# Loading the first top-1 rows ahead of the third raw weight chunk, turning them one step later, and placing the first h buffer 384 bytes further up

## The chip, the cores and the metric

The kernel runs on one core of a Trainium2 chip. A run's time is the device time of one execution in microseconds (us). The kernel before took 1204.45 us in the median of 3 runs (1203.0 to 1206.32). The profiled execution took 1203.51 us, and its trace has a span of 1201.9 us. Names of engines: PE is TensorE's matmul, PEld its weight load (of the stationary operand, the left one of a matmul), DVE is VectorE, ACT is ScalarE, POOL is GpSimd, and SP is SyncE, which here only issues DMAs. A name with a q (SPq, ACTq, POOLq) is that engine's queue of DMA issues and register work.

## What is computed

The reference runs three layers after one another on 4 sequences of 576 tokens, in float32:

```
x = attention(q, k, v)                       # 8 heads of 64, causal window of 128, ALiBi
x = top1_moe(x, w_gate, w1[8], w2[8])        # D 512, F 1024, each token to its best expert
out = sum_e p_e * (relu(x @ w1[e]) @ w2[e])  # 4 dense experts, shares p from domain_probs
```

In the top-1 layer a token's logits against w_gate pick one of 8 experts, and its result is scaled by the softmax weight of that expert. Each of these products is formed from high and low parts of both factors (hi x hi, hi x lo, lo x hi), so every product of a 128x512 tile stands three times on PE.

## The kernel before

**Attention.** The work runs in 80 steps ("duos": two heads, one tile of up to 128 query rows; 16 head pairs of 5 tiles). The PE program interleaves, in step j, the scores of duo j, the turning (transposing) of the probabilities of duo j-2 (`turn_probs`), the product with v of duo j-4 (`pv`, L1630), and the turning back of duo j-5 together with its gate logits (`back`, L1646). After step 79 only the lagging parts are left: `pv` and `back` of the last duos. Each engine works its own list in order; semaphores tie the lists together.

**From attention to the top-1 layer.** As each of the 4 sequences (batches) is done, DVE ranks its tokens by expert, and POOL scatters its rows into a DRAM table `xs_dram`, sorted by expert (`scatter`, L636, five indirect DMAs a batch). After the second batch DVE chooses the expert that has most rows so far as the first one. Its first two tiles of 128 rows (EARLY = 2) therefore can be computed before the last batch is ranked. SP loads their rows from `xs_dram` (L499, tile `x_rows`) as soon as three batches have been scattered (semaphore `scattered`), and their AUX columns beside them (L500). PE turns the rows (`turn_rows`, L1662), ACT rounds the turned rows to the high part (`x_high`, L896), DVE takes the low part (`xt_low`, L1211), and PE starts `up(0)`, 24 matmuls of 128x512 (L1701) in two halves, with `rank(3)` of the last batch between the halves.

**Weights of the top-1 experts.** An expert has 4 chunks of 1 MB. Each is loaded twice: by a DMA of POOL's queue that rounds to the high part (`load_hi`), and by a DMA of SP's queue as raw float32 (`load_raw`, L464) into one of two buffers. The low part is raw minus high. For the first expert POOL makes it for chunks 0 and 1 (`split`, L647), and DVE for chunks 2 and 3 (`split_down`, L1413). `load_raw(c)` with c >= 2 waits for `split_done >= c - 1`, because chunk c takes the buffer of chunk c - 2.

**Top-1 tiles and the dense layer.** 21 tiles follow (20 stand in a loop or written out after the first): `up` (L1701), `down` (L1717), turning of h (L1728) and of the next rows (L1662). Then 48 units of the dense layer, u = 0 to 47: `up2(u)` is 42 matmuls of 128x384 (L1803), `down2(u)` is 36 matmuls of 128x512 (L1860), six for each of six tiles t of 128 tokens. In `down2` the stationary operand is a 512-byte piece of a row of the h buffers, `Hh[b][:, f, t*128:(t+1)*128]` or the same piece of `Hl[b]`, with b = u % 2; the moving operand is `W2h[b]` or `W2l[b]`. So even units use the first pair of h buffers (h2_hi0, h2_lo0), odd units the second (h2_hi1, h2_lo1). PE's order is up2(0), up2(1), down2(0), up2(2), down2(1), and so on.

**Places in SBUF.** Everything is placed by hand. A region `rows` of 41600 bytes per partition ends where `misc` begins. h2_hi1 stands 20480 bytes behind the start of `rows` (behind `out_sums`), h2_hi0 at the start of `misc`, thus 41600 - 20480 = 21120 bytes behind h2_hi1. Each of the four h buffers has 6144 bytes (12 x 512). W2h[0] and W2h[1] are 65536 bytes apart. Behind h2_lo0 in `misc` come ident (the identity with which PE turns), share_token and the route tables. The lines that matter here:

```python
rows = region(RT * XW * 4)                       # 20 * 520 * 4 = 41600
zeros = nc.alloc_sbuf_tensor_at("zeros", [P, XW], F32, offset=misc[0])
x0_raw = nc.alloc_sbuf_tensor_at("x2_first_raw", [P, KC, 4, HALF_T], F32, offset=misc[0])
Hh = [place("h2_hi0", [P, 2, 2 * HALF_T], F32R, misc), hh1]
...
if j == TURN_EARLY:
    turn_rows(0)
```

Of the kernel before, what the change touches and what calls it, by code (L numbers as in the profile page):

```python
# [18 lines left out]
P = 128  # L19
# [46 lines left out]
DUOS = STEPS // 2  # L66
# [16 lines left out]
def build(nc, qk, v_in, w_gate, weights, probs, out):  # L83
# [3 lines left out]
    with ExitStack() as ctx:  # L87
# [8 lines left out]
        def place(name, shape, dt, cursor):  # L96

            size = 4
            for n in shape[1:]:
                size *= n  # L100
            at = cursor[0]
            cursor[0] += (size + 31) // 32 * 32
            assert cursor[0] <= cursor[1], (name, cursor)
            return nc.alloc_sbuf_tensor_at(name, shape, dt, offset=at)
# [11 lines left out]
        misc = [top[0], nc.sbuf_usable_end]  # L116
# [100 lines left out]

        zeros = nc.alloc_sbuf_tensor_at("zeros", [P, XW], F32, offset=misc[0])
        x0_raw = nc.alloc_sbuf_tensor_at("x2_first_raw", [P, KC, 4, HALF_T], F32, offset=misc[0])
        Hh = [place("h2_hi0", [P, 2, 2 * HALF_T], F32R, misc), hh1]  # L220
        Hl = [place("h2_lo0", [P, 2, 2 * HALF_T], F32R, misc), hl1]
        ident = place("ident", [P, P], F32, misc)
# [121 lines left out]
        HI_AFTER = {12: (0,), 14: (1, 2), 15: (3,)}  # L344
        ZERO_AFTER = 2
        RAW_AFTER = NP - 3
        TURN_EARLY = DUOS + 2
        WARM_FIRST = 5
        WARM_SECOND = 5
        PIECES = [(1, 0), (1, 1), (0, 0), (0, 1)]  # L350
# [11 lines left out]
        def hi_buffer(n):  # L362
            return (n + 2) % 3
# [81 lines left out]
        def _(sp):  # L445
# [14 lines left out]
            def load_raw(c, expert):  # L460

                if c >= 2:
                    sp.wait_ge(split_done, c - 1)
                sp.dma_start(raw[:, c % 2, :],  # L464
                             weights[:, bass.ds((expert * CHUNKS + c % CHUNKS) * CHUNK, CHUNK)]).then_inc(raw_in[c % 2], 16)
# [10 lines left out]
            for n in range(2, NP):  # L476
# [11 lines left out]
                if n == RAW_AFTER:  # L488
                    sp.wait_ge(chosen, 1)
                    first = sp.value_load(tab_p[0:1, 0:1], min_val=0, max_val=E1 - 1)  # L490
                    second = sp.value_load(tab_p[0:1, 1:2], min_val=0, max_val=E1 - 1)
                    apart(sp)
                if RAW_AFTER <= n < RAW_AFTER + 2:
                    load_raw(n - RAW_AFTER, first)
            load_raw(2, first)

            sp.wait_ge(scattered, 16 * QT * (B - 1))
            for i in range(EARLY):
                sp.dma_start(xr_sb[:, i, :], xs_dram[bass.ds(first * CAP + i * P, P), 0:D]).then_inc(early_in[i], 16)  # L499
                sp.dma_start(ys_dram[i * P:(i + 1) * P, D:XW],  # L500
                             xs_dram[bass.ds(first * CAP + i * P, P), D:XW]).then_inc(early_aux, 16)
            load_raw(3, first)
            load_raw(4, second)
            sp.wait_ge(xrows_in, 16)
# [46 lines left out]
        def _(pool):  # L551
# [164 lines left out]
            with pool.Fori(2, E1 // 2) as j:  # L716
                for odd in range(2):
                    stream(j * 2 + odd, odd, False)

            _, down_end = last_uses(E1 - 2)  # L720
            pool.wait_ge(tiles_done, down_end)
            pool.sem_inc(slot0_free, 1)
# [131 lines left out]
        def _(act):  # L854
# [39 lines left out]
            def x_high(i):  # L894
                act.wait_ge(xt_turned, i + 1)
                a.copy(xh_sb[:].rearrange("p c t -> p (c t)"), ps[:, x_bank(i), :]).then_inc(xt_hi, 1)  # L896

            for j in range(DUOS + LAGS):
# [11 lines left out]
                if j % QT >= QT - 2 and ACT_CASTS <= n < NP:  # L910
# [3 lines left out]
                    a.copy(qkh[:, hi_buffer(n), 1, h], qk_sb[:, n % 2, 1, h]).then_inc(k_cast, 1)  # L914
                if j == TURN_EARLY + 1:
                    x_high(0)
# [190 lines left out]
        def _(dve):  # L1107
# [101 lines left out]
            def xt_low(i):  # L1209
                dve.wait_ge(xt_hi, i + 1)  # L1210
                v.tensor_tensor(xl_sb[:].rearrange("p c t -> p (c t)"), ps[:, x_bank(i), :],  # L1211
                                xh_sb[:].rearrange("p c t -> p (c t)").bitcast(F32), ALU.subtract).then_inc(xt_lo, 1)
# [31 lines left out]
            def share():  # L1244

                dve.wait_ge(probs_in, 16)
                dve.wait_ge(consts, CONSTS)
                link(v.tensor_reduce(dps[:, 0, :], dp_sb[:], AX.X, ALU.add))
                link(v.tensor_scalar(dps[:, 1, :], dps[:, 0, :], 1e-9, None, ALU.add))
                link(v.reciprocal(dps[:, 0, :], dps[:, 1, :]))  # L1250
                v.tensor_tensor(pn_sb[:], dp_sb[:], dps[:, 0, :].unsqueeze(2).broadcast_to([P, RT, E2]),
                                ALU.mult).then_inc(shares, 1)
                link(v.tensor_scalar(tt[:, 3, :], i_row, float(P), None, ALU.mult))
# [104 lines left out]
            for j in range(DUOS + LAGS):  # L1358
# [31 lines left out]
                if j == SHARE_AT:  # L1390
                    share()
                if j == TURN_EARLY + 1:
                    xt_low(0)
# [185 lines left out]
        def _(pe):  # L1579
# [26 lines left out]
            def turn_probs(j):  # L1606
                pe.wait_ge(probs_ready, j + 1)
                pe.wait_ge(turned_copied, j + 1)
                t = j % QT
                m = ROWS[t]  # L1610
                for hd in range(2):
                    for i, (_, c, w) in enumerate(key_blocks(t)):
                        at = hd * turned_width(t) + i * m
                        last = turn(ps[0:w, 2 + j % BANKS, at:at + m],  # L1614
                                    sp_sb[0:m, (2 * j + hd) % (2 * SOFT_DUOS), c:c + w], ident[0:m, 0:m])
                last.then_inc(probs_turned, 1)

            def pv(j):
                pe.wait_ge(turned_copied, j + 1 + BANKS)
                n, t = divmod(j, QT)  # L1620
                m = ROWS[t]
                if t == 0:
                    pe.wait_ge(v_loaded[n % 2], (n // 2 + 1) * 16)
                if j >= BANKS:
                    pe.wait_ge(heads_copied, j - BANKS + 1)
                blocks = key_blocks(t)
                for i, (kb, _, w) in enumerate(blocks):
                    for hd in range(2):
                        c0, v0 = hd * turned_width(t) + i * m, (kb * 2 + hd) * DH
                        last = mm(ps[hd * DH:(hd + 1) * DH, 4 + j % BANKS, 0:m], v_sb[0:w, n % 2, v0:v0 + DH],  # L1630
                                  pt_sb[0:w, j % SOFT_DUOS, c0:c0 + m], start=(i == 0), stop=(i == len(blocks) - 1))
                last.then_inc(pv_done, 1)
# [16 lines left out]
            def rank(b):  # L1649
                pe.wait_ge(onehot_made, b + 1)  # L1650
                pe.wait_ge(heads_normed, 2 + 2 * min(NP, b * PAIRS + PAIRS + 1))
                oh, n = onehot[:].rearrange("p t e -> p (t e)"), QT * E1
                mm(ps[:, 7, RANKS_AT:RANKS_AT + n], upper[:], oh, start=True, stop=True)
                mm(ps[:, 7, RANKS_AT + n:RANKS_AT + 2 * n], ones[:], oh, start=True, stop=True).then_inc(ranks_done, 1)

            def turn_rows(i):
                if isinstance(i, int) and i < EARLY:
                    pe.wait_ge(early_in[i], 16)
                else:
                    pe.wait_ge(xrows_in, (i + (1 - EARLY)) * 16)  # L1660
                for c in range(DC):
                    last = turn(ps[:, x_bank(i), c * P:(c + 1) * P], xr_sb[:, x_buffer(i), c * P:(c + 1) * P], ident[:])  # L1662
                last.then_inc(xt_turned, 1)
# [3 lines left out]
            for j in range(DUOS + LAGS):  # L1667
# [8 lines left out]
                for b in batch_due(j, 6):  # L1676
                    pe.wait_ge(consts, CONSTS)
                    rank(b)
                if j == TURN_EARLY:
                    turn_rows(0)  # L1680
# [243 lines left out]
```

## Time and profile before

| | us |
|---|---|
| median of 3 runs | 1204.45 (1203.0 to 1206.32) |
| profiled execution | 1203.51 |
| its span | 1201.9 |
| PE busy in the span | 1173.3 (98%) |
| attention and routing, until up(0) starts | 0 to 170.7 |
| top-1 tiles | 170.7 to 438 |
| dense units | 438 to 1191 |

PE is the engine that is busy nearly all the time, and the chain of waits that ended last lies on it for 91% of the span. The granted clock of PE is full (2.4 GHz) but for two places in the page's 40 slices of 30 us: the start and the slice that begins at 150 us. There the top-1 layer begins.

### The profile page before, as it was taken

Reading aid. Unit: us, or ns where it says so; the run is one execution under the profiler, and the core shown is the slowest. Engines: PE = TensorE matmul, PEld = TensorE weight load, DVE = VectorE, ACT = ScalarE, POOL = GpSimd, SP = SyncE. Lnnn points to the kernel's source line nnn. Section 1 sums busy time; section 2 is a strip of 40 time slices with the busy share of each in tenths; the row PEclk is TensorE's granted clock in tenths of the full one; section 3 lists DMA queues with packets and bytes.
Section 4 is the critical chain, followed back from the end, with each engine's and each line's share of the span. In section 5 each row is a group of like instructions: output and inputs, shape, how many; then the busy total and the mean of one; then the engine's idle time right before and its main releaser. Section 6 shows DMA issues by size and latency. Waiting matters only on the chain.

```text
span 1201.9 us, 19315 instructions
## 1 busy us (share of the span) xinstructions
PE 1173.3 (98%) x6456; PEld 1022.9 (85%) x6457; DVE 702.8 (58%) x1589; ACT 436.3 (36%) x920; POOL 799.9 (67%) x541
## 2 busy tenths in 40 slices
PE   8999889999999999999999999999999999999996
PEld 6887667888888888899999998888999999998885
DVE  6778757222222256666666666666666666666664
ACT  6777731111121243333333333333333333333330
POOL 7668756676666756578658776587678676666552
PEclk9999989999999999999999999999999999999999
DMA  9998967988888522222211132122111221111101
GB/s 299 333 321 245 328 230 250 337 302 322 320 316 321 208 72 79 80 80 79 79 71 71 71 110 78 67 89 79 71 70 71 88 106 71 69 56 56 67 35 52
DMA packets 47853, 181.75 MB, mean 151 GB/s; under 512 B 10016, under 2 KB 16160, under 8 KB 32032
## 3 DMA queue, kind: packets, MB, share of 16 engines
q1 hardware_dynamic: 28880, 111.95, 26.7%
q0 software_dynamic: 9536, 56.64, 13.3%
q10 hardware_dynamic: 9360, 12.17, 3.0%
q8 instruction: 45, 0.74, 0.2%
q14 instruction: 32, 0.26, 0.1%
HBM read 161.45 MB, written 19.36 MB: 150 GB/s over the span
## 4 chain that ended last, share of the span: by engine, by line
PE 91%; DVE 3%; DMA 2%; POOL 1%; ACT 1%; issue 1%; POOLq 0%; ACTq 0%; SPq 0%; DVEq 0%
PE ps L1860 33%; PE ps L1803 29%; PE ps L1701 9%; PE ps L1717 9%; PE ps L1630 2%; PE ps L1646 2%; PE ps L1614 2%; PE ps L1728 1%; DMA qk_raw<-q_k_turned 1%; PE ps L1602 1%; PE ps L1603 1%; PE ps L1662 1%; ACT scores_probs L883 0%; PE ps L1756 0%; DMA x_rows<-x_by_expert 0%
## 5 line engine op out<-in xcount | busy, mean ns | idle before, releaser
L1556 DVE SCALAR_TENSOR_TENSOR out_sums<-ps,share_token,out_sums 128x512 f32<-128x512 f32 x270 | 202.5, 750 | 134.2 <-PE ps L1860 132.8
L1860 PE MATMUL ps<-w_hi,h_hi 128*128 128x512 f32 x576 | 226.7, 394 | 0.0
L1860 PE MATMUL ps<-w_hi,h_lo 128*128 128x512 f32 x576 | 226.3, 393 | 0.0
L1803 PE MATMUL ps<-x_hi,w_hi 128*128 128x384 f32 x672 | 224.8, 334 | 1.2 <-DVE h_lo L1540 1.2
L1860 PE MATMUL ps<-w_lo,h_hi 128*128 128x512 f32 x576 | 225.9, 392 | 0.0
L1803 PE MATMUL ps<-x_lo,w_hi 128*128 128x384 f32 x672 | 224.8, 335 | 0.0
L1803 PE MATMUL ps<-x_hi,w_lo 128*128 128x384 f32 x672 | 224.8, 334 | 0.0
L765 POOL TENSOR_TENSOR w_lo<-w_raw,w_hi 128x1024 fp32r<-128x1024 f32 x48 | 115.3, 2402 | 160.3 <-ACT w_hi L1030 160.2
L647 POOL TENSOR_TENSOR w_split<-w_raw,w_split 128x2048 fp32r<-128x2048 f32 x30 | 137.8, 4600 | 61.9 <-DMA w_split<-weights 40.1
L1057 ACT ACTIVATE h_hi<-ps 128x384 fp32r<-128x384 f32 x192 | 90.4, 493 | 207.2 <-DVE ps L1525 153.0
L760 POOL TENSOR_TENSOR w_lo<-w_raw,w_hi 128x1024 fp32r<-128x1024 f32 x48 | 116.0, 2416 | 55.1 <-ACT w_hi L1041 55.0
L741 POOL TENSOR_TENSOR w_raw<-w_raw 128x256 f32<-128x256 f32 x188 | 138.9, 739 | 14.7
L1030 ACT CAST w_hi<-w_raw 128x1024 fp32r<-128x1024 f32 x47 | 49.6, 1055 | 264.4 <-PE ps L1860 264.4
L1803 PEld LDWEIGHTS ps<-x_hi,w_hi 128*128 128x128 f32 x672 | 126.1, 188 | 3.4 <-issue 1.5
L1860 PEld LDWEIGHTS ps<-w_hi,h_lo 128*128 128x128 f32 x576 | 108.2, 188 | 24.1
L1803 PEld LDWEIGHTS ps<-x_hi,w_lo 128*128 128x128 f32 x672 | 126.1, 188 | 2.0
L1860 PEld LDWEIGHTS ps<-w_lo,h_hi 128*128 128x128 f32 x576 | 108.4, 188 | 22.3
L1860 PEld LDWEIGHTS ps<-w_hi,h_hi 128*128 128x128 f32 x576 | 108.4, 188 | 22.3
L1803 PEld LDWEIGHTS ps<-x_lo,w_hi 128*128 128x128 f32 x672 | 126.1, 188 | 0.0
L1540 DVE SCALAR_TENSOR_TENSOR h_lo<-ps,h_hi 128x384 fp32r<-128x384 f32 x192 | 106.2, 553 | 12.8 <-ACT h_hi L1057 7.8
L1701 PE MATMUL ps<-w_split,x_t_hi 128*128 (+1 forms) x336 | 107.4, 401 | 1.7 <-DVE x_t_lo L1211 1.6
L1717 PE MATMUL ps<-w_split,h_t_hi 128*128 (+1 forms) x320 | 100.9, 396 | 0.7 <-DVE y L1232 0.7
(233 smaller groups left out, 1866.9 us busy)
## 6 DMA issues: line engine op xcount, KB each, us to landing
w_raw<-weights SPq DMA_DIRECT2D x80, 1024.0 KB, 4.7
w_split<-weights POOLq DMA_DIRECT2D x32, 1024.0 KB, 8.0
qk_split<-q_k_turned POOLq DMA_DIRECT2D x9, 1152.0 KB, 9.9
qk_raw<-q_k_turned SPq DMA_DIRECT2D x14, 576.0 KB, 5.9
v<-v_tiles SPq DMA_DIRECT2D x16, 320.0 KB, 4.2
y_sorted<-y ACTq DMA_DIRECT2D x20, 256.0 KB, 3.2
x_rows<-x_by_expert ACTq DMA_DIRECT2D x19, 256.0 KB, 4.6
x_by_expert<-zeros SPq DMA_DIRECT2D x16, 260.0 KB, 9.5
```

The lines of the kernel that those rows point to most:

```text
L647: g.tensor_tensor(Wl[slot][:, c, :], raw[:, i % 2, :], Wh[slot][:, c, :].bitcast(F32), ALU.subtract).then_inc(split_done, 1)
L741: g.tensor_tensor(to, x, y, op).then_inc(w_sums, 1)
L760: g.tensor_tensor(Ul[u % 2][:, 3:7].rearrange("p o x -> p (o x)"), raw[:, sums_at(u), 0:4 * KC * P], Uh[u % 2][:, 3:7].rearrange("p o x -> ...
L765: g.tensor_tensor(W2l[u % 2][:].rearrange("p f x -> p (f x)"), raw[:, u % 2, 4 * KC * P:UNIT], W2h[u % 2][:].rearrange("p f x -> p (f x)") ...
L1030: a.copy(W2h[u % 2][:].rearrange("p f x -> p (f x)"), raw[:, u % 2, 4 * KC * P:UNIT]).then_inc(w2_hi, 1)
L1057: a.activation(Hh[u % 2][:, f, half * HALF_T:(half + 1) * HALF_T], ps[:, bank, 0:HALF_T], ACT.Relu).then_inc(h2_hi, 1)
L1540: v.scalar_tensor_tensor(out=Hl[u % 2][:, f, cols], in0=ps[:, bank, 0:HALF_T], scalar=0.0, in1=Hh[u % 2][:, f, cols].bitcast(F32), op0=ALU ...
L1556: v.scalar_tensor_tensor(out=a_, in0=ps[:, 4 + t % 3, :], scalar=share_, in1=a_, op0=ALU.mult, op1=ALU.add).then_inc(acc_done, 1)
L1701: last = mm(ps[:, half, :], x[:, c, :], part(w, half, c * HALF), start=(k == 0), stop=(k == 3 * DC - 1))
L1717: last = mm(ps[:, y_bank(i), :], h[:, f, :], part(w, 2 + half, f % n * D), start=(f == 0 and k == 0), stop=(f == 2 * n - 1 and k == 2))
L1803: last = mm(ps[:, bank, 0:HALF_T], wt[:, w, c * P:(c + 1) * P], xt[:, c, x, :], start=(k == 0), stop=(k == 3 * KC - 1))
L1860: last = mm(ps[:, 4 + t % 3, :], ht[:, f, t * P:(t + 1) * P], wt[:, f, :], start=(k == 0), stop=(k == n - 1))
```

## The change

Three edits. SP's program loads the first two tiles of top-1 rows (with their AUX columns) before `load_raw(2, first)`, where they stood behind it. `TURN_EARLY` goes up by one, so PE turns the first tile of rows after `pv` of duo 79 and `back` of duo 78 instead of before these two (ACT's and DVE's parts follow the constant, but stand at the same place among their neighbours). And `misc` is advanced by 3 * 128 = 384 bytes ahead of h2_hi0; zeros and x2_first_raw keep their place, and h2_hi0, h2_lo0, ident, share_token and the route tables behind them move up by 384 bytes, while product_1, which is placed from the end of SBUF, stays.

```diff
         x0_raw = nc.alloc_sbuf_tensor_at("x2_first_raw", [P, KC, 4, HALF_T], F32, offset=misc[0])
+        misc[0] += 3 * P
         Hh = [place("h2_hi0", [P, 2, 2 * HALF_T], F32R, misc), hh1]
         Hl = [place("h2_lo0", [P, 2, 2 * HALF_T], F32R, misc), hl1]
...
-        TURN_EARLY = DUOS + 2
+        TURN_EARLY = DUOS + 3
...
-            load_raw(2, first)
-
             sp.wait_ge(scattered, 16 * QT * (B - 1))
             for i in range(EARLY):
                 sp.dma_start(xr_sb[:, i, :], xs_dram[bass.ds(first * CAP + i * P, P), 0:D]).then_inc(early_in[i], 16)
                 sp.dma_start(ys_dram[i * P:(i + 1) * P, D:XW],
                              xs_dram[bass.ds(first * CAP + i * P, P), D:XW]).then_inc(early_aux, 16)
+            load_raw(2, first)
             load_raw(3, first)
```

SP's queue before, at the end of attention (L464 is `load_raw`, L457 the load of v, L499 and L500 the rows and their AUX columns):

```order
L457 DMA v<-v_tiles 128x640
L464 ISA
L464 DMA w_raw<-weights 128x2048
L499 ISA
L499 DMA x_rows<-x_by_expert 128x512
L500 ISA
L500 DMA y_sorted<-x_by_expert 128x8
L499 ISA
L499 DMA x_rows<-x_by_expert 128x512
L500 ISA
L500 DMA y_sorted<-x_by_expert 128x8
L464 ISA
```

SP's queue now, at the same place (the line numbers differ by one: L465 is `load_raw`, L498 and L499 the rows and AUX columns):

```order
L458 DMA v<-v_tiles 128x640
L498 ISA
L498 DMA x_rows<-x_by_expert 128x512
L499 ISA
L499 DMA y_sorted<-x_by_expert 128x8
L498 ISA
L498 DMA x_rows<-x_by_expert 128x512
L499 ISA
L499 DMA y_sorted<-x_by_expert 128x8
L465 ISA
L465 DMA w_raw<-weights 128x2048
```

The four loads of rows and columns have moved ahead of one chunk load, and with them ahead of its wait for `split_done >= 1`.

PE's list at the end of attention (L1630 is `pv`, L1646 `back`, L1662 the turning of x_rows, L1701 `up(0)`):

```order
 L1630 MATMUL ps<-probs_t,v 64x128 x4
 L1646 MATMUL ps<-ident_gate,heads_t 128x144
+L1630 MATMUL ps<-probs_t,v 64x64 x4
+L1646 MATMUL ps<-ident_gate,heads_t 128x144
 L1662 MATMUL ps<-ident,x_rows 128x128 x4
-L1630 MATMUL ps<-probs_t,v 64x64 x4
-L1646 MATMUL ps<-ident_gate,heads_t 128x144
 L1646 MATMUL ps<-ident_gate,heads_t 64x144
 L1701 MATMUL ps<-w_split,x_t_hi 128x512 x2
```

The last product with v and the turning back of duo 78 now stand ahead of the first turning of rows; the turning back of duo 79 stays behind it.

## Rows read from the trace of the kernel before

**Rows 1.** Page, part 4: the chain that ended last, shares by engine.

```profile
PE 91%; DVE 3%; DMA 2%; POOL 1%; ACT 1%; issue 1%; POOLq 0%; ACTq 0%; SPq 0%; DVEq 0%
```

**Rows 2.** Chain of waits in order of time: start us, us, what.

```profile
157.11 4.55 POOL w_split L647
...
162.38 4.70 DMA x_rows<-x_by_expert
...
167.13 1.12 PE ps L1662 x4
...
170.69 5.37 PE ps L1701 x12
...
176.43 2.84 PE ps L1701 x12
```

**Rows 3.** Timeline, POOL: start us, us, engine, line, operation, names, shapes, count [idle before].

```profile
156.18 0.91 POOL L636 DMA_INDIRECT x_by_expert<-x,token_place  x1 [0.30 <-issue]
```

**Rows 4.** Windows from:to; length, busy PE, PEld, DVE, ACT, POOL, PEclk, DMA share, GB/s.

```profile
159.00:161.70 2.70, 2.70 (x28) 1.81 (x26) 0.98 (x5) 1.52 (x5) 2.70 (x2) 1.00 0.00 0
165.50:167.10 1.60, 0.00 (x0) 0.00 (x0) 0.00 (x0) 0.00 (x0) 0.60 (x1) 0.52 0.98 359
170.60:175.80 5.20, 5.12 (x12) 4.08 (x13) 2.75 (x11) 0.24 (x1) 1.39 (x3) 0.50 0.39 124
206.00:208.30 2.30, 1.06 (x8) 0.86 (x8) 0.85 (x3) 1.41 (x3) 2.30 (x2) 1.00 0.93 367
```

**Rows 5.** Timeline, SP's queue: the first issue of AUX columns.

```profile
162.91 0.65 SPq L500 DMA_DIRECT2D y_sorted<-x_by_expert  x1
```

**Rows 6.** Tile x_rows, over the whole span: DMA times from issue to landing.

```profile
DMA to landing us min/median/max: 2.5/4.6/8.9
```

**Rows 7.** Timeline, PE: end of attention.

```profile
156.31 0.60 PE L1630 MATMUL ps<-probs_t,v 128*64 128x64 f32 x8
...
162.29 0.51 PE L1646 MATMUL ps<-ident_gate,heads_t 128*128 128x144 f32 x2
```

**Rows 8.** Timeline, ACT and DVE: from the turned rows to the split of chunk 2.

```profile
168.28 0.59 ACT L896 CAST x_t_hi<-ps 128x512 fp32r<-128x512 f32 x1 [7.13 <-PE ps L1662]
...
169.90 0.68 DVE L1211 TENSOR_TENSOR x_t_lo<-ps,x_t_hi 128x512 fp32r<-128x512 f32 x1
...
173.18 0.07 DVE L1275 MEMSET onehot<- 64x8 f32 x1
...
180.97 2.28 DVE L1413 TENSOR_TENSOR w_split<-w_raw,w_split 128x2048 fp32r<-128x2048 f32 x1
```

**Rows 9.** Tile w_raw, window 150 to 190: DMA times to landing.

```profile
DMA to landing us min/median/max: 4.5/5.0/5.5
```

**Rows 10.** Chain of waits in the dense layer, two stretches.

```profile
454.22 8.37 PE ps L1860 x36
...
469.87 8.20 PE ps L1860 x36
...
911.37 8.20 PE ps L1860 x36
...
926.88 8.37 PE ps L1860 x36
```

**Rows 11.** Timeline, PE: matmuls of one odd and one even unit.

```profile
915.10 0.39 PE L1860 MATMUL ps<-w_hi,h_lo 128*128 128x512 f32 x1
...
919.18 0.39 PE L1860 MATMUL ps<-w_hi,h_lo 128*128 128x512 f32 x1
...
930.66 0.39 PE L1860 MATMUL ps<-w_hi,h_lo 128*128 128x512 f32 x1
...
934.85 0.40 PE L1860 MATMUL ps<-w_hi,h_lo 128*128 128x512 f32 x1
```

**Rows 12.** Tile ident: turnings by line, ns min/median/max of one.

```profile
L1662 PE MATMUL ps<-ident,x_rows x84: 270/272/476, 167.1 to 410.5; 128*128 128x128 f32 x84
...
L1748 PE MATMUL ps<-ident,y_rows x24: 271/273/273, 410.6 to 419.6; 128*128 128x128 f32 x24
```

## Prediction

> **What bounds the kernel now.** I read the page's chain first: PE holds 91% of it [rows 1], so a change shows in the time only where PE waits, or where its instructions become shorter. Then I read the chain in order of time for a place where PE waits, and found one large one, where the top-1 layer begins. PE ends the turning back of duo 77 at 162.29 + 0.51 = 162.80 [rows 7] and has nothing until 167.13, when it turns the first top-1 rows [rows 2]; the reader is to see that the step between is the DMA of x_rows, issued at 162.38 and landed 4.70 us later, and ahead of it POOL's split of chunk 0, which ends at 157.11 + 4.55 = 161.66. That split is what SP's chunk load waited for, and the rows stand behind that load in SP's queue. Last I read the windows around it: the granted clock is 0.52 in 165.5 to 167.1 and 0.50 in 170.6 to 175.8 [rows 4], that is 1.2 GHz in place of 2.4, so the first half of up(0) takes 5.37 us where the second half, again at full clock, takes 2.84 for the same 12 matmuls [rows 2].
>
> The second place is spread over the dense layer. Its units alternate: down2 takes 8.37 us in unit 0, 8.20 in unit 1, and the same two values far later [rows 10]. The slow ones are the even units, whose stationary operand comes from the h buffers that the change moves.
>
> **The early rows.** Nothing is computed more or less; four DMAs on SP's queue and eight PE instructions change places. The rows then wait only for the third batch's scatter. POOL ends its last scatter instruction at 156.18 + 0.91 = 157.09 [rows 3], and the DMA engines move nothing at all from 159.0 to 161.7 [rows 4], so the data are down by 159.0. I take 159.5 for SP's release, with the receipt; it can't be later than about 161.7, since the wait was found fulfilled then. The rows go out at about 159.7. The quickest load of such a tile took 2.5 us and the one of before 4.7, beside 1 MB of weights [rows 2, 6]; the engines are idle now, so I take 2.5 to 3, thus a landing at 162.2 to 162.7.
>
> PE meanwhile goes on at 162.80 with the last product with v (0.60, by that of the last duo of an earlier pair) and the turning back of duo 78 (0.51, as that of duo 77) [rows 7], which it did before at half clock behind the rows. Less some 0.1 by which such instructions overlap, it comes to the rows at about 163.8, a good 1 us after they have landed. Four turnings take half of the 1.12 us that they took at half clock, 0.56 [rows 2], so they end at 164.4. ACT's cast (0.59) and DVE's low part (0.68) follow [rows 8], with about 0.15 us of steps between: up(0) starts at 165.8 instead of 170.69. Term 1: 4.9 us. If SP is released as late as 161.7, the rows land at 164.4 instead, and 0.6 us of it is lost; if they take 4.7 us from 159.7, they land at 164.4 too.
>
> Then the clock. PE stands still for only about 1.3 us, between the last turning back (near 164.6) and up(0), instead of 4.3. A like stretch stands in the trace: from 206.0 to 208.3 PE has 1.06 us of turnings (they too) and is idle for the rest, and the clock stays at 1.00 [rows 4]. So I let up(0) run at full clock: its first half takes 2.84 instead of 5.37. Term 2: 2.5 us. (With the clock down as before, this term turns negative; it is a rival below.)
>
> One rule speaks against this. The Trainium skill, TensorE: Matmul & The Clock Gate, Part 4 (PE-mode transpose), says that turnings don't count as work for the clock gate in the way matmuls do; by it the new stretch of turning and standing still would let the clock fall, and the time would be that of the third rival, 1197.8. The window at 206 us, nearly all turnings and idleness at full clock, speaks against it here.
>
> What else could hold up(0) or its sequel? Its weights: chunks 0 and 1 are split at 161.66 and one such split (4.55, [rows 2]) later, about 166.2, before PE needs them (165.8 and 168.6). rank(3) needs the one-hot marks, which DVE sets 173.18 + 0.07 - 170.58 = 2.67 us after the end of the low part [rows 8]: at 168.4, against PE's 165.8 + 2.84 = 168.6, so at most a tie. Chunk 2 of the raw weights now stands behind the rows on SP: with up to 0.65 for an issue (and 162.91 - 162.38 = 0.53 from one to the next) [rows 2, 5] the four end by 162.3, so its load goes out near 162.5 instead of just after 161.66, lands within 5.5 us [rows 9], thus by 168, and DVE needs it for its split 7.4 us earlier than at 180.97 [rows 8], at 173.6. Cover: 5 us; beyond it each microsecond would cost one. `load_raw(3)` behind it waits for the second split, at 166.2, as before. POOL's second batch of weight loads and the last scatter hang on DVE's ranking, and the tables on DVE behind it; all of that starts from PE's and DVE's steps above and moves with them. From there to the dense layer the chain is PE, nearly without gaps, so I let the whole 7.4 us pass to the end.
>
> **The 384 bytes.** h2_hi1 and h2_hi0 are 21120 bytes apart, which is 41 x 512 + 128; with the change it is 21504 = 42 x 512. The W2 buffers of the two parities are 65536 bytes apart, a multiple of 512 too. So against each other and against the moving operand, modulo 512, the two parities now differ by 128 bytes, and after the change not at all. Does that make the 0.17 us? In an even unit 18 matmuls take 934.85 - 930.66 = 4.19 us, in an odd one 919.18 - 915.10 = 4.08 [rows 11]: 233 ns against 227, over three tiles t, while the h piece goes on by 512 bytes a tile. A cost that stays the same over steps of 512 bytes is one of the place modulo 512, and that is what the change makes equal. What is left as a difference between the parities is the slot of the weights. I take the full difference: between 8.37 - 8.20 = 0.17 us a unit, and 0.14, by which an even unit with the next up2 (469.87 - 454.22 = 15.65) exceeds an odd one (926.88 - 911.37 = 15.51) [rows 10]. Term 3: 24 units x 0.16 = 3.8 us (3.4 to 4.1). PE has no gap between units there, so it passes to the end. The bounds, if the place is not what counts, are 0 and, if the new place is worse, a loss (fourth rival).
>
> ident, share_token and the tables move by 384 bytes as well. ident is the moving operand of turnings; those from x_rows and those from y_rows, whose rows are 2080 bytes apart and so start at other places modulo 512, take 272 and 273 ns [rows 12]. I take 0 for it, within half a microsecond either way.
>
> Another rule speaks against term 3. The Trainium skill, SBUF — State Buffer, Who interferes with whom, gives TensorE two independent read ports and says that it never waits on anyone; by it the place of an h buffer could cost nothing and the time would be that of the second rival, 1197.0. The alternating 8.37 and 8.20 need some cause, which that rule doesn't offer.
>
> **The sum.** 4.9 + 2.5 + 3.8 = 11.2 us. The profiled execution took 1203.51 us (span 1201.9), so it would become 1192.3; the median shown is 0.94 above it, so I forecast 1193.2. A measurement of this kernel tells about 0.3%, 3.6 us, from no change (its three runs spread by 3.3).
>
> **Rivals.**
> 1. The forecast, both parts work: 1193.2, with its own range 1190 to 1195.5. Chance 0.71.
> 2. The place of h2_hi0 doesn't matter; the even units are slow for their weight slot or for what other engines do beside them. For it: the other engines' work beside the units isn't compared here. Against it: the slots lie a multiple of 512 apart, and the difference is the same at 454 and 926 us. Only terms 1 and 2: 1204.45 - 7.4 = 1197.0. Chance 0.12.
> 3. The clock falls in spite of the shorter stop, because turnings and small matmuls precede it. With half clock until 175.8 as before, the first half of up(0) from 165.8 ends at 171.2, rank with it at 171.6, and of the second half 4.2 / 5.37 x 12 = 9.4 matmuls are done at 175.8; the rest takes 0.6, so it ends at 176.4 instead of 176.43 + 2.84 = 179.27. Gain 2.9 + 3.8 = 6.7: 1197.8. Chance 0.07.
> 4. Slower: at its new place the weight load from the h buffers collides with the streaming of W2. Place: the 864 matmuls of the 24 even units. It decides from 7.4 us / 864 = 8.6 ns more each, 233 to 242 ns. Its top is a load of 188 ns that no longer hides at all; with 20 ns more each, the time is 1204.45 - 7.4 + 17.3 = 1214. For it: the place does something (6 ns). Against it: the second buffer has the same place modulo 512 and is the quick one. Chance 0.04.
> 5. The rows don't come earlier in effect: the release of `scattered` or another load delays them as long as before, or the gain ends in a later wait (tables, second expert's weights). Against it: the idle DMA engines from 159.0 on. Only term 3 stays: 1200.7, at the edge of no change. Chance 0.06.
>
> Faster by more than 0.3%: cases 1, 2, 3 and half of 5, 0.92; within 0.3%: 0.04; slower: 0.04. The range is 1189.8 to 1198.3: it takes in cases 1 to 3, and about 0.1 lies outside.
>
> **What would show it.** The chain after should show the DMA of x_rows no longer in it, or landing before 163; up(0) starting near 165.8 and its two halves alike, near 2.8 us; PEclk 1.00 from 160 to 180; chunk 2's split on DVE near 173.6 without a wait for w_raw. All down2 rows of the chain should be 8.20. The prediction is wrong if PEclk still falls near 166, if even units stay at 8.37, or if the top-1 tiles show a wait for weights that they didn't have.

## The result, and the profile after

The changed kernel takes 1194.69 us, the median of 19 runs (1191.14 to 1204.0), against 1205.39 (19 runs, 1202.45 to 1211.21) for the kernel before: ratio 0.9915, 95% interval 0.9899 to 0.9931. Its profiled execution took 1194.13 us, span 1192.5. The forecast was 1193.2.

The chain's shares by engine, as in [rows 1]:

```profile
PE 79%; DMA 7%; issue 5%; POOL 4%; DVE 2%; ACT 1%; POOLq 1%; SPq 0%; DVEq 0%; ACTq 0%
```

PE falls from 91% to 79%, though its busy share of the span is 98% in both. DMA and POOL have grown: the chain now runs through the stream of top-1 weights for a while, which it did not before. That is the place to look for lost time.

First the start of the top-1 layer. SP's queue (start us, us, engine, line, operation), which answers [rows 5], and tile x_rows from 155 to 166 us, which answers [rows 6]:

```profile
159.28 0.34 SPq L498 DMA_DIRECT2D x_rows<-x_by_expert  x1
...
162.01 0.43 SPq L465 DMA_DIRECT2D w_raw<-weights  x1
```

```profile
DMA to landing us min/median/max: 2.7/2.8/2.9
```

The rows go out 3.1 us sooner and take 2.8 us in place of 4.70. The chain over the same stretch, which answers [rows 2]:

```profile
163.38 0.44 PE ps L1662 x4
163.81 0.39 PE ps L1646 x2
164.20 1.06 issue
165.26 3.00 PE ps L1701 x12
...
168.63 2.83 PE ps L1701 x12
```

No DMA and no POOL stands in it now, and the halves of up(0) are nearly alike: 3.00 and 2.83 us, against 5.37 and 2.84. The windows, in the columns of [rows 4], show the granted clock at 1.00, which is 2.4 GHz, through the turnings and up(0); the last row is a stop of PE, to which I come below:

```profile
160.00:165.20 5.20, 4.20 (x40) 2.90 (x40) 2.78 (x12) 0.96 (x2) 5.20 (x2) 1.00 0.78 221
165.20:171.50 6.30, 6.24 (x30) 5.22 (x31) 4.18 (x19) 0.83 (x2) 2.30 (x5) 1.00 0.91 341
...
350.99:352.75 1.76, 0.38 (x2) 0.00 (x1) 0.00 (x0) 0.60 (x1) 1.62 (x1) 1.00 1.02 410
```

Two rows of DVE that answer [rows 8], the end of the one-hot marks (forecast near 168.4) and the split of chunk 2 (near 173.6):

```profile
167.62 0.07 DVE L1275 MEMSET onehot<- 64x8 f32 x1
...
173.16 2.28 DVE L1413 TENSOR_TENSOR w_split<-w_raw,w_split 128x2048 fp32r<-128x2048 f32 x1
```

The dense layer, as in [rows 10], two units at its start and one in its middle. Even units take 8.20 us like odd ones:

```profile
448.53 8.20 PE ps L1860 x36
...
464.03 8.20 PE ps L1860 x36
...
918.88 8.20 PE ps L1860 x36
```

Third, what was lost between. In the timeline of PE (the brackets: idle before, and what ended it) the rows of the fourth top-1 tile arrive after PE does, and much later a product waits for a weight split:

```profile
198.12 0.66 PE L1662 MATMUL ps<-ident,x_rows 128*128 128x128 f32 x4 [0.59 <-DMA x_rows<-x_by_expert]
...
201.35 0.72 PE L1701 MATMUL ps<-w_split,x_t_hi 128*128 x2 [1.69 <-DVE x_t_lo L1211]
...
352.75 0.72 PE L1701 MATMUL ps<-w_split,x_t_hi 128*128 x2 [1.38 <-POOL w_split L647]
```

How long the load of those rows took, by the view of tile x_rows: the one load from 193 to 206 us in the kernel before, then the two from 188 to 200 us now, of which the slower is meant.

```profile
DMA to landing us min/median/max: 7.4/7.4/7.4
...
DMA to landing us min/median/max: 2.8/5.8/8.8
```

POOL at the second place:

```profile
342.38 4.60 POOL L647 TENSOR_TENSOR w_split<-w_raw,w_split 128x2048 fp32r<-128x2048 f32 x1 [6.87 <-DMA w_split<-weights]
346.92 1.09 POOL L692 DMA_DIRECT2D w_split<-weights  x2
348.03 4.59 POOL L647 TENSOR_TENSOR w_split<-w_raw,w_split 128x2048 fp32r<-128x2048 f32 x1
```

POOL stands still for 6.87 us, waiting for a load that POOL itself issued only after the last split of the expert before. The stream thus has a period of its own, about 30.5 us an expert. The kernel before had it too, with PE's product just behind the split (POOL and PE of its trace):

```profile
347.37 4.61 POOL L647 TENSOR_TENSOR w_split<-w_raw,w_split 128x2048 fp32r<-128x2048 f32 x1 [6.83 <-DMA w_split<-weights]
...
353.03 4.62 POOL L647 TENSOR_TENSOR w_split<-w_raw,w_split 128x2048 fp32r<-128x2048 f32 x1
...
358.42 0.62 PE L1701 MATMUL ps<-w_split,x_t_hi 128*128 x2
```

The split that PE needs starts at 348.03 now and started at 353.03 before. The stream came 5 us earlier, PE came 7.2 us earlier, and the slack before had been about 0.7.

How far ahead of the kernel before each point lies, by the starts of PE's matmuls in the two profiled executions:

| point | gain, us |
|---|---|
| up(0), first half | 5.43 (0.40 of it attention, which ended earlier in this execution) |
| up(0), second half | 7.79 |
| third tile's up, 191.8 | 7.83 |
| fourth tile's up, 201.4 | 7.00 |
| up of the tile at 348.4 | 7.21 |
| next tile, 362.3 | 5.55 |
| first dense product | 5.65 |
| last dense product | 9.35 |

### The profile page after: what moved, and what is told of

Its sections match the earlier page's. It is cut to its first block, busy times and chain, and to the rows that moved or that the text cites. A ratio compares the mean times of both kernels' runs of the same rounds, so it can differ in the third digit from the quotient of the medians.

```text
span 1192.5 us, 19315 instructions
## 1 busy us (share of the span) xinstructions
PE 1165.0 (98%) x6456; PEld 1019.9 (86%) x6457; DVE 703.8 (59%) x1589; ACT 436.6 (37%) x920; POOL 799.4 (67%) x541
## 4 chain that ended last, share of the span: by engine, by line
PE 79%; DMA 7%; issue 5%; POOL 4%; DVE 2%; ACT 1%; POOLq 1%; SPq 0%; DVEq 0%; ACTq 0%
PE ps L1860 33%; PE ps L1803 29%; DMA w_raw<-weights 3%; PE ps L1717 3%; PE ps L1701 3%; PE ps L1630 3%; POOL w_split L647 3%; DMA w_split<-weights 3%; PE ps L1646 2%; PE ps L1614 2%; PE ps L1602 1%; DMA qk_raw<-q_k_turned 1%; PE ps L1603 1%; POOL k_lo L587 0%; PE ps L1756 0%
## 5 line engine op out<-in xcount | busy, mean ns | idle before, releaser
L1701 PE MATMUL ps<-w_split,x_t_hi 128*128 (+1 forms) x336 | 105.8, 396 | 4.6 <-DVE x_t_lo L1211 2.2
```

Of the source, the lines that this page charges most:

```text
L1701: last = mm(ps[:, half, :], x[:, c, :], part(w, half, c * HALF), start=(k == 0), stop=(k == 3 * DC - 1))
```

## The experiments

The theory of the prediction is a sum of three terms that reach the end. Against it stand two others: that the place of the h buffer is not what counts, and, after a look at the trace, that TensorE now reaches the streamed weights earlier than GpSimd can deliver them, so that part of the front's gain is lost (the stream, below). All timed ratios are to the kernel before on the same chip. Where an expectation speaks of the fourth expert near 200 us, the fourth tile of rows is meant.

**The early rows alone** (the kernel before, with SP's order and the turning changed, h as it was):

```diff
-        TURN_EARLY = DUOS + 2
+        TURN_EARLY = DUOS + 3
...
-            load_raw(2, first)
             sp.wait_ge(scattered, 16 * QT * (B - 1))
...
+            load_raw(2, first)
             load_raw(3, first)
```

> The early rows alone, without the 384 bytes. My theory: the two parts add up. up(0) starts near 165.3 at full clock, up(1) near 173.3 as in the changed kernel, but only about 5.7 us of the 7.8 us reach the dense layer, because PE meets the weight stream of the top-1 experts: a wait of about 1.4 us for POOL's split near 351 stands here too. Even down2 units stay at 8.37. Time about 5.7 us below the kernel before, ratio 0.995. Rival: the loss in the top-1 tiles comes from the moved tables and buffers (the 384 bytes), not from the stream; then there is no such wait here and the gain is about 7.4 us, ratio 0.994 or lower.

Measured: 1198.1 us (6 runs, 1196.48 to 1204.33), ratio 0.9941 (0.992 to 0.9962), an interval that holds the ratios of both theories. The trace decides between them: the waits for splits stand here too, though nothing was moved in SBUF. The front does what it does in the changed kernel: from the start of the turning back of duo 77 to up(0) 3.37 us (before 8.40, changed 3.37), first half at full clock. The profiled execution took 1204.33 us, though, with two waits for splits, the second followed by a lower clock. PE's timeline and a window:

```profile
352.05 0.72 PE L1700 MATMUL ps<-w_split,x_t_hi 128*128 x2 [1.84 <-POOL w_split L646]
...
357.56 1.21 PE L1700 MATMUL ps<-w_split,x_t_hi 128*128 x2 [2.48 <-POOL w_split L646]
```

```profile
357.50:360.00 2.50, 2.44 (x6) 1.97 (x7) 0.00 (x0) 0.00 (x0) 0.35 (x1) 0.52 1.05 423
```

From up(0) to the dense layer it took 272.24 us there, 5.2 more than the 267.07 of the changed kernel. So the loss near 350 us is not one size: it differs by execution, and can eat most of the 7.4.

**The 384 bytes alone:**

```diff
+        misc[0] += 3 * P
         Hh = [place("h2_hi0", [P, 2, 2 * HALF_T], F32R, misc), hh1]
```

> The 384 bytes alone. My theory: the place of the first h buffer modulo 512 costs the even units 0.17 us each; all down2 units take 8.20, up(0) still starts near 170.7 at half clock; time about 3.7 us below the kernel before, ratio 0.997. Rival (the weight slot, or what other engines do beside the even units, makes them slow): even units stay at 8.37 and the time is that of the kernel before, ratio 1.000. Both of these leave the top-1 tiles as they were.

Measured: 1202.35 us (10 runs, 1198.71 to 1204.54), ratio 0.9962 (0.9943 to 0.9982). All down2 of its chain take 8.20 us; first to last dense matmul is 750.67 us, against 754.32 before. That is 3.65 us, and the theory that the place doesn't count falls. Two things came otherwise than expected. Attention ended later in this execution (clock 0.70 from 130 to 135 us), so up(0) started at 173.97. And its first half took only 4.13 us, with the rows as late as before, so that PE was more than a microsecond early against its stream here as well; a product then waited for a split:

```profile
361.41 0.73 PE L1702 MATMUL ps<-w_split,x_t_hi 128*128 x2 [0.64 <-POOL w_split L648]
```

**The clock alone** (the kernel before with ten idle matmuls, 256 columns each, while PE waits for the rows):

```diff
+        FILL = 10
...
+                    for k in range(FILL):
+                        mm(ps[:, 2, 0:2 * P], ident[:], mask[:], start=True, stop=True)
```

> The kernel before with ten idle matmuls (identity times mask, 256 columns, into the bank that the turned rows take next) ahead of the first turning of rows, so that PE works while the rows are on their way. My theory of term 2: the half clock comes from PE's standstill of 4.3 us. Then the clock stays at 1.00, the first half of up(0) takes about 2.8 instead of 5.37, the steps ahead of it about 1 us less, and up(0) ends about 3.4 us earlier than at 179.3; of this the time gains up to 3.4 us, ratio 0.997. Rival: the clock falls at the start of the layer for another reason (turnings and small products don't keep it up, or it falls with the last scores); then the first half stays at 5.4 and the time is that of the kernel before or a little above, ratio 1.000.

Measured: 1203.49 us (12 runs, 1200.64 to 1213.28), ratio 1.0004 (0.9982 to 1.0026): no gain that can be told, and the expected 0.997 is outside the interval. Yet the clock stays up, as its chain shows:

```profile
162.91 4.71 DMA x_rows<-x_by_expert
...
170.46 2.99 PE ps L1704 x12
...
173.82 2.83 PE ps L1704 x12
```

up(0) starts 7.67 us after the turning back of duo 77 (before 8.40), and its first half takes 2.99. Both gains together are 3.1 us. Of these the trace loses 1.05 at the fourth tile's rows (9.79 us from the third tile's up to the fourth's, before 8.74) and 0.9 near 357, where PE waits for a split. The first rows are as late here as in the kernel before, so both losses come from PE being early, not from the DMAs that the change moves. That speaks for the stream and the rows as the place of the loss, though it is one trace. What remains, about 1.1 us or 0.1%, lies within the interval.

**The stream's next loads ahead of its last split** (the changed kernel; GpSimd's loop over the experts is written out for it):

```diff
-                pool.wait_ge(h_ready, up_end)
-                load(0)
-                load(1)
...
-                for i in range(2 if w1_first else 1, CHUNKS):
+                for i in range(2 if w1_first else 1, CHUNKS - 1):
                     split(slot, e, i, TOP1_ORDER[i])
+                if e + 1 < E1:
+                    ahead(e + 1, 1 - slot)
+                split(slot, e, CHUNKS - 1, TOP1_ORDER[CHUNKS - 1])
```

> The changed kernel with POOL's stream of experts written so that the two first chunk loads of the next expert are issued ahead of the split of the last chunk of this one, instead of behind it. My theory: the part of the gain that is lost in the top-1 tiles (1.7 us near 351) is lost because the stream's own chain (load, landing, split, on POOL in order) is now as long as PE's work; the loads then run beside a split of 4.6 us, the stream gets ahead, the wait near 351 goes, and the time is about 1.7 us below the changed kernel, ratio against the kernel before about 0.990. Rival: the stream is bound by the DMA engines, so the earlier loads only delay the raw loads and the rows beside them; the wait stays or moves, and the time is that of the changed kernel (0.9915) or above.

Measured: 1194.7 us (6 runs, 1193.48 to 1197.27), ratio 0.9914 (0.9895 to 0.9933), as the changed kernel. In its trace the wait for the split is gone, and here the fourth tile's rows came in time as well: from up(0) to the dense layer 264.55 us, 2.5 less than 267.07. But attention ended 1.7 us later, so that the span is only 0.8 us shorter, and the median is the same. To see whether that was chance I ran it again beside the changed kernel itself (no edit).

> The changed kernel once more, beside e9_ahead, so that the two are compared on one chip. Theory (GpSimd's stream of top-1 weights is late in every execution of it): from the first matmul of the first top-1 up product to the first of the dense layer about 267.1 us, as in its first profile, with a wait for a weight split of 1.4 to 1.7 us near 350 us and about 0.8 us lost at the fourth expert near 200 us. Rival (the stall was chance of one execution): that stretch takes 264.6 to 265 us here and no product waits for a split. Its time should be 0.990 to 0.993 of the kernel before.

> The changed kernel with the next expert's first two weight loads issued ahead of the last split in GpSimd's stream, again, beside a_twin. Theory (the stream is late in every execution of the changed kernel): the stretch from the first top-1 up product to the dense layer takes 264.6 us against some 267, and the median is about 2 us below that of a_twin (ratio to the kernel before 0.989 against 0.991). Rival (the stall is chance, or the time won is taken back elsewhere): the same median as a_twin within 0.5 us.

Measured: 1193.74 (6 runs, 1192.39 to 1201.43, ratio 0.9911, 0.9886 to 0.9937) for the changed kernel, 1194.09 (5 runs, 1192.12 to 1194.94, ratio 0.9899, 0.988 to 0.9919) with the loads ahead. The two are not told apart, as the rival of the second expectation had it. This execution of the changed kernel has no wait for a split at all: 266.22 us from up(0) to the dense layer. "In every execution" is refuted, and so is the rival's 264.6 to 265, since the fourth tile's rows were late again (0.82 us) and each top-1 tile took 12.29 us here instead of 12.25, for which I have no cause. With the loads ahead it took 266.05, again with late rows. POOL's work for the same expert, from 332.13 on, and the end of its work for the one before (L721 issues an expert's first two loads, ahead of the last split of the one before; L692 its other two):

```profile
313.69 1.13 POOL L692 DMA_DIRECT2D w_split<-weights  x2 [7.91 <-PE ps L1724]
...
323.94 1.09 POOL L721 DMA_DIRECT2D w_split<-weights  x2
325.05 4.63 POOL L647 TENSOR_TENSOR w_split<-w_raw,w_split 128x2048 fp32r<-128x2048 f32 x1
332.13 4.62 POOL L647 TENSOR_TENSOR w_split<-w_raw,w_split 128x2048 fp32r<-128x2048 f32 x1 [2.46 <-DMA w_raw<-weights]
338.27 1.13 POOL L692 DMA_DIRECT2D w_split<-weights  x2 [1.53 <-PE ps L1724]
339.42 4.61 POOL L647 TENSOR_TENSOR w_split<-w_raw,w_split 128x2048 fp32r<-128x2048 f32 x1
```

Its idle time ahead of the expert's first split is 2.46 us instead of 6.87, and it now waits for a raw load. The second split, the one that PE waited for, starts at 339.42, against 348.03 in the first profile of the changed kernel and 346.41 in its second. The stream has got so far ahead that POOL waits for PE in turn (7.91 us). In this execution attention was longer, though: the window from 130 to 135 us of the kernel with the loads ahead, and then of the changed kernel in its second profile:

```profile
130.00:135.00 5.00, 5.00 (x31) 4.00 (x31) 3.65 (x18) 4.45 (x16) 4.62 (x5) 0.54 0.90 289
```

```profile
130.00:135.00 5.00, 4.46 (x44) 3.52 (x45) 4.44 (x24) 4.50 (x16) 4.69 (x4) 1.00 0.90 300
```

After a wait of 1.58 and 1.65 us for a split of q and k, which ends near 129 us in both, the clock fell in the one and not in the other, and the turning back of duo 77 starts at 163.55 in place of 161.73.

**Place by itself, or place relative to the weights** (the changed kernel; W2 and the second h buffers 128 bytes up, the first h buffers 384 bytes down, so that they are back at their old address; by 512 bytes all of them moved by 128):

```diff
-        top = [base]
+        top = [base + P]
...
-        misc[0] += 3 * P
+        misc[0] -= P
```

> The changed kernel with W2 and all four h buffers 128 bytes up, so that the first h buffer lies again at the very address it had in the kernel before, while W2 and every h buffer have the same remainder by 512. Theory (what counts is where h, the stationary operand, lies relative to the weights that move): even and odd units of 36 down matmuls all take 8.20 us. Rival 1 (the address of the first h buffer itself counts): even units take 8.37 again, odd ones 8.20 or 8.37. Rival 2 (the remainder 128 by 512 is the good one): even and odd units all take 8.37, 4 us more each for the 24 even and the 24 odd units.

Its chain:

```profile
445.60 8.20 PE ps L1860 x36
...
461.11 8.20 PE ps L1860 x36
```

All 8.20, at the very address that took 8.37 before. What counts is the place relative to W2, the only other operand of these matmuls; the other buffers of those regions moved along with it. The moved tables are no rival: ident and share_token are back at their old addresses here. The one execution took 1191.21 us; its fourth tile's rows came in time and no split was late (264.60 us from up(0) to the dense layer).

**Other places** (the changed kernel; distances from W2 modulo 512, even and odd units):

```diff
+        late[0] += 3 * P
...
-        misc[0] += 3 * P
+        misc[0] += P
```

> The changed kernel with the h buffers at other places relative to W2 (by 512 bytes): those of even units 256 away, those of odd units 384 away (0 and 0 in the changed kernel, 128 and 0 before). Theory A (any place but 0 costs): 36 down matmuls take 8.37 us in even and in odd units, +4 us for each kind, some 7.5 us more than the changed kernel in all. Theory B (only 128 collides): all take 8.20. Theory C (it depends on bit 7 of the distance, half a 256): even 8.20, odd 8.37.

```diff
+        late[0] += 192
...
-        misc[0] += 3 * P
+        misc[0] += 320
```

> The changed kernel with the h buffers at places that are no multiple of 128 from W2 (by 512 bytes): even units 448 away, odd units 192 away. Theory A (any place but 0 costs): all units take 8.37 us. Theory B (only 128 collides): all 8.20. If the cost grows with the overlap of some smaller granule, values between 8.20 and 8.37 or above are seen.

An even and then an odd unit of each, first at 256 and 384, then at 448 and 192:

```profile
455.33 8.20 PE ps L1861 x36
...
470.84 8.37 PE ps L1861 x36
```

```profile
449.30 8.24 PE ps L1861 x36
...
464.85 8.24 PE ps L1861 x36
```

Theory C of the first of these expectations holds: 256 is as good as 0, 384 as bad as 128. The places between cost a part. Mean time from one matmul to the next within a down2: in even units 228.5 ns at 0, 228.7 at 256, 229.9 at 448, 233.2 at 128; in odd units 228.1 at 0, 229.4 at 192, 232.8 at 384. The executions took 1204.84 us (the first; two waits for splits, 4.9 us in all, and 3.9 us in the dense layer) and 1197.16 us.

**The turnings left ahead of the last product with v** (the changed kernel with `TURN_EARLY = DUOS + 2`, in which the 384 bytes were left out as well):

```diff
-        misc[0] += 3 * P
...
-        TURN_EARLY = DUOS + 3
+        TURN_EARLY = DUOS + 2
```

> The changed kernel with the transposes of the first top-1 rows left at their old place, ahead of the last product with v; rows early and 384 bytes as changed. Theory (moving the transposes is worth next to nothing once the rows are there in time): from the last matmul of the last duo's product with v to the first up product within 0.5 us of the changed kernel's 2.5 us, allowing for the 4 transposes that lie ahead of that product now; the first up product starts 0.3 us sooner to 0.3 later, and both its halves take 2.6 us from first to last matmul. Rival (the order matters, since the rows land at about 163 us, where the product waits behind them): TensorE waits 1 to 2 us for the rows ahead of the last product with v, and the first up product starts later by that.

```profile
162.69 0.66 PE ps L1661 x4
163.34 0.53 PE ps L1629 x8
163.87 0.85 PE ps L1645 x4
164.73 0.76 issue
165.49 3.00 PE ps L1700 x12
```

The text on record says that the 384 bytes were kept; that was an error of mine, and its down2 alternate between 8.37 and 8.20 again. For the front this changes nothing: from the turning back of duo 77 to up(0) it takes 3.31 us, the changed kernel 3.37. Once the rows are early, the order of the turnings is worth nothing here. Its one execution took 1196.89 us.

**Both placements and the stream's order, timed** (the kernel of the 128 bytes again, and the same with the next loads ahead; the edits are those above):

> The kernel of e5_base once more, now timed: its one execution took 1191.21 us, 2.5 us less than the median of a_twin. Theory (the 128 bytes further up change nothing beside the changed kernel; that execution was one in which neither the fourth expert's rows nor a weight split came late): median 1193 to 1196 us, ratio to the kernel before 0.990 to 0.992, and the dense layer 750.6 us from first to last matmul. Rival (the place of W2 by 512 bytes helps some other stage): 1191 to 1192 us, ratio at most 0.989.

> The kernel of e5_rounds with the next expert's first two weight loads ahead of the last split, as in e9_ahead. Theory (in a good part of the executions without it a product waits 1.4 to 5 us for a split near 350 us, with it in none): no wait for a split in its trace; its slowest timed execution stays under 1198 us, while e5_rounds has some at 1198 or above; the median at most 1 us below that of e5_rounds. Rival (the order of the loads costs as much elsewhere): the median the same or above, and slow executions in both.

Measured: 1196.66 us (12 runs, 1193.45 to 1211.17), ratio 0.9927 (0.9898 to 0.9955), and 1195.08 (6 runs, 1193.21 to 1195.61), ratio 0.9894 (0.9866 to 0.9921). The first median lies above the 1193 to 1196 of its expectation and far from the rival's 1191 to 1192: the single 1191.21 was a good execution, not a better kernel. With the loads ahead there is no wait for a split and no run above 1198, as expected; the median is 1.6 us lower, where at most 1 was expected, and the intervals overlap. I don't count that as shown, since the profiled execution without them took 1202.26 us with no wait for a split either: it lost its time in attention, where the clock was at 0.66 from 115 to 125 us. No version here is measurably faster than the changed kernel.

## Why the prediction was right, point by point

1. **Term 1, 4.9 us.** Counted from the start of the turning back of duo 77, up(0) comes at 3.37 us instead of 8.40: 5.03. SP issued the rows at 159.28 (expected near 159.7) and they landed some 2.8 us later, before PE came to them, as said. Turning the rows behind the last product adds nothing to it.
2. **Term 2, 2.5 us.** 5.37 became 3.00: 2.4. PE stopped for 1.06 us and the clock stayed at 1.00. The rival with a falling clock is out in this kernel, and the idle matmuls show that the stop is what had brought it down: with the rows as late as before but no long stop, the half takes 2.99.
3. **Term 3, 3.8 us.** 3.70 between the first and the last dense matmul, 3.65 by itself. The argument by places modulo 512 gave the right result, though the period is shorter: 256 is as good as 0. And it is the distance from W2 that counts, not the address: with everything moved alike, the old address is quick. The Trainium skill, SBUF — State Buffer, Who interferes with whom, gives the matmul's moving operand and the weight load independent read ports; the 233.2 and 228.5 ns of otherwise equal units disagree, and the measurement decides.
4. **"So I let the whole 7.4 us pass to the end": this step failed.** 7.8 us had been won at up(0)'s second half (0.4 of it in attention), 5.65 were left at the dense layer. The trace loses 0.83 at the fourth tile's rows, issued at 189.2 and landed 8.8 us later among weight loads (7.4 in the kernel before), and 1.66 at the streamed weights; some 0.3 came back because the other tiles took 12.25 us instead of 12.27. I had listed this kind of wait in rival 5 and as a sign against me, but only as a case in which the whole gain is lost, with 0.06. It was a partial loss that joined the forecast. The cover should have been worked out for each expert: split chunk 1 at 353.0 + 4.6 = 357.6 against PE's being ready for it at 355.6 + 2.7 = 358.3 leaves 0.7 us, less than the 7.4 that PE gains, unless the stream moves as well. The stream did move, by 5.0 here; by 8.5 in the first execution with the 128 bytes and 0.2 in the one of the early rows alone.
5. **The size.** 11.2 us were expected between the profiled executions and 9.4 came (1201.9 to 1192.5): 5.03 + 2.36 + 3.70 from the three terms, less 2.15 lost on the way, and 0.40 by luck, since attention was that much shorter. Between the medians 10.7 came. The forecast of 1193.2 was 1.5 us low. Of this 0.94 is the kernel before, whose median was 1205.39 in 19 runs and 1204.45 in the three that the forecast started from; the rest is less than the loss in point 4. The splits are late in some executions only: of the nine profiles with PE early and the stream's old order, four show a wait for a split (0.75, 1.4, 4.3 and 4.9 us) and five none; the three with the loads ahead none. The fourth tile's rows are late nearly always: by 0.8 to 1.3 us in ten of these twelve profiles, where their load took 8.8 to 9.2 us, and in time in the other two, in the kernel before and with the 384 bytes alone, where it took 7.4 to 7.7. How often either befalls the executions without a trace is not known, so the 10.7 is not accounted for term by term. (The chances of cases 1 to 3 and half of 5 add up to 0.93, not 0.92.)

Left open: whether moving those loads pays. Their traces lose the wait, yet all three show the clock down from 130 to 135 us in attention (0.51, 0.54, 0.56) and reach duo 77 some 1.8 us later than the two profiles of the changed kernel; of the eleven other profiles one shows it in that stretch (0.70, the 384 bytes alone). Why an order of GpSimd's that comes after attention should do that, no run tells. A late duo 77 alone is nothing special: with the early rows alone and with 448 and 192 bytes it came about as late (163.23 and 163.54), at full clock in that stretch. Nor do I know why the stream's pace differs between executions; raw and high parts of the weights arrive at different times from about 210 us on. Why the fourth tile's rows take longer to land in most executions with PE early is open as well.

## What to carry to other kernels

A gain ahead of a stage that is fed by its own stream is worth at most the stream's slack plus what the stream itself moves up: work out, for each later consumer, when its data are ready and when they would now be needed. A stall is paid twice if the granted clock falls in it (here 4.33 us of standing still, then 2.4 us in up(0)), so a shorter stop can give back more than its own length. Where two alternating buffers give different times for equal matmuls, compare their distances from the moving operand early on.

## What the runs showed of the hardware

- By the six distances read here, the distance between stationary and moving operand matters modulo 256 bytes: in 36 matmuls of 512 columns 8.20 us at 0 and 256, 8.37 at 128 and 384, 8.24 at 192 and 448. All were read in this kernel alone.
- A stop does not decide the clock by its length alone. Near 129 us almost the same stop, 1.58 and 1.65 us of waiting for a split of q and k, was followed by 0.54 with the loads ahead and by 1.00 in the changed kernel beside it (130 to 135 us). The longest such stop, 2.15 us with 448 and 192 bytes, was followed by 1.00.
- The same binary's top-1 stretch took 267.07 and 266.22 us, and 264.60 and 266.50 with the 128 bytes: the arrival of rows and weights differs between executions, while the dense layer repeated to 0.04 us (750.62 to 750.66).
